# A fused attention and two-expert-layer kernel: the attention stage's gate matmuls split into two column tiles and moved ahead of the query transposes

### What does this kernel compute?

```python
# attention: local window of 16 and block maxima/means of 32 tokens
scores_all = np.concatenate([scores_l_m, scores_s], axis=-1)      # masked local, block summaries
a = np.exp(scores_all - scores_all.max(-1, keepdims=True))
a = a / (a.sum(-1, keepdims=True) + 1e-09)
x = np.matmul(a, np.concatenate([v, v_sum], axis=2))              # -> x: (3072, 512)
# first expert layer
skip_score = x @ w_skip                       # w_skip (512)
logits = x @ w_gate                           # w_gate (512, 8)
y = gate_w * (relu(x @ w1[e]) @ w2[e])        # e = argmax(logits), where skip_score > 0
x = x + y
# second expert layer: logits = x @ w2_gate (512, 8); tokens taken by experts of capacity 384
```

### What was edited?

The gates of a tile are computed as two groups of 64 tokens: for each chunk, two matmuls with 64 loaded columns each, which write partitions 0 to 63 and 64 to 127 of the same bank. The call stands directly behind attend, and the turn of the next queries, which stood between the two, now stands behind the gates.

```diff
+                to = lg_last if t == NT - 1 else lg
                 for c in range(C):
-                    last = mm(lg_last if t == NT - 1 else lg, xT_att[t % 2][:, c, :], gate_weights[:, c, :], start=(c == 0), stop=(c == C - 1),
-                              skip_group_check=True)
+                    for x in range(2):
+                        r = slice(x * QH, (x + 1) * QH)
+                        last = mm(to[r, :], xT_att[t % 2][:, c, r], gate_weights[:, c, :], start=(c == 0), stop=(c == C - 1),
+                                  skip_group_check=True)
                 last.then_inc(s.gates_done, 1)
...
                     attend(g - 1)
-                if g % 2 == 0 and g // 2 + 2 < NT:
-                    turn_queries(g // 2 + 2)
                 if g % 2 == 0 and g >= 4:
...
                     gates(g // 2 - 2)
+                if g % 2 == 0 and g // 2 + 2 < NT:
+                    turn_queries(g // 2 + 2)
                 if g == HT + 1:
                     gates(NT - 1)
```

### Where does the old version spend its time?

The page is one execution under the profiler, slowest core; times in us unless marked ns, Lnnn a source line. Parts: engine busy times, 40 slices in busy tenths (PEclk is TensorE's granted clock), DMA queues, the critical chain, the costliest instruction groups (busy, mean ns, idle before and its releaser), DMA issues.

```text
span 795.8 us, 14663 instructions
## 1 busy us (share of the span) xinstructions
PE 733.4 (92%) x5014; PEld 499.3 (63%) x5014; DVE 352.6 (44%) x1458; ACT 211.7 (27%) x661; POOL 186.4 (23%) x248
## 2 busy tenths in 40 slices
PE   4789999998899999996289999999999999999995
PEld 3779898987767877883165555555545546454552
DVE  5577877786112111215765627365373645500000
ACT  3578787881111111110011111111102111121210
POOL 7375656631111111111010202102020020220000
PEclk8799999998899999998559999999999999999998
DMA  9999996695782558401060606125070330761001
GB/s 225 214 205 229 242 243 149 169 266 200 253 326 61 196 218 312 163 8 10 24 229 24 257 13 241 51 79 199 13 265 26 137 143 14 266 226 66 26 1 40
DMA packets 130487, 119.94 MB, mean 151 GB/s; under 512 B 95875, under 2 KB 95875, under 8 KB 130241
## 3 DMA queue, kind: packets, MB, share of 16 engines
q1 hardware_dynamic: 115312, 87.71, 36.2%
q10 hardware_dynamic: 9360, 15.47, 6.4%
q0 software_dynamic: 5760, 16.03, 5.6%
HBM read 105.95 MB, written 16.50 MB: 154 GB/s over the span
## 4 chain that ended last, share of the span: by engine, by line
PE 82%; DVE 7%; DMA 3%; POOL 2%; issue 2%; SPq 2%; ACTq 0%; POOLq 0%; ACT 0%; DVEq 0%
PE bank L1200 22%; PE bank L1215 21%; PE bank L1081 9%; PE bank L1098 9%; PE bank L922 4%; PE bank L1133 3%; PE bank L944 3%; PE bank L932 2%; PE bank L966 2%; PE bank L1162 2%; POOL scratch L694 1%; PE bank L909 1%; PE bank L956 1%; DMA weights<-in_v 1%; PE bank L1061 1%
## 5 line engine op out<-in xcount | busy, mean ns | idle before, releaser
L1200 PE MATMUL bank<-scratch,weights 128*128 128x384 f32 x512 | 176.8, 497 | 0.1
L1215 PE MATMUL bank<-weights,scratch 128*128 128x512 f32 x384 | 175.2, 600 | 0.0
L1200 PEld LDWEIGHTS bank<-scratch,weights 128*128 128x128 f32 x512 | 94.0, 191 | 63.1 <-issue 9.5
L1215 PEld LDWEIGHTS bank<-weights,scratch 128*128 128x128 f32 x384 | 69.6, 190 | 70.7 <-issue 68.4
L1291 ACT ACTIVATE scratch<-shared,neg_max 128x120 f32<-128x120 f32 x192 | 73.5, 387 | 31.4 <-DVE neg_max L1445 24.5
L1396 ACT ACTIVATE scratch<-bank 128x384 f32<-128x384 f32 x64 | 31.5, 492 | 152.6 <-PE bank L1200 152.6
L1081 PEld LDWEIGHTS bank<-mix,weights 128*128 128x128 f32 x512 | 61.9, 199 | 5.4 <-issue 5.4
L1081 PE MATMUL bank<-mix,weights 128*128 128x128 f32 x512 | 62.8, 283 | 1.8 <-DVE mix L1680 1.8
L694 POOL TENSOR_TENSOR scratch<-scratch,row_inv 128x480 f32<-128x480 f32 x48 | 47.3, 986 | 70.5 <-DVE row_inv L1455 69.9
L859 POOL DMA_INDIRECT out<-scratch,idx x24 | 24.4, 1015 | 148.7 <-ACT scratch L1402 146.9
L1098 PE MATMUL bank<-weights,mix 128*128 128x512 f32 x128 | 58.2, 597 | 0.0
(11 more groups left out here) (249 smaller groups left out, 948.4 us busy)
## 6 DMA issues: line engine op xcount, KB each, us to landing
weights<-in_moe_w SPq DMA_DIRECT2D x20, 2048.0 KB, 7.9
scratch<-in_moe_w SPq DMA_DIRECT2D x8, 2048.0 KB, 15.5
weights<-in_moe_w ACTq DMA_DIRECT2D x16, 512.0 KB, 5.3
mix<-in_v SPq DMA_DIRECT2D x40, 192.0 KB
rows<-row SPq DMA_DIRECT2D x24, 264.5 KB, 3.6
scratch<-in_q SPq DMA_DIRECT2D x24, 256.0 KB, 4.8
weights<-in_k SPq DMA_DIRECT2D x21, 256.0 KB, 5.3
weights<-in_v ACTq DMA_DIRECT2D x24, 192.0 KB, 4.0
```

The source lines that it names most:

```text
L1200: last = mm(hb2[f % 2][:, 0:CAP], w1_sb[odd][:, c, f * P:(f + 1) * P], xT2[odd][:, c, :], start=(c == 0), stop=(c == C - 1), skip_group_ch ...
L1215: last = mm(yb2[c % 2][:, :], hT2[odd][:, f, c * P:(c + 1) * P], w2_sb[odd][:, f, :], start=(f == 0), stop=(f == FC - 1), skip_group_check ...
```

### How long did it take before?

| | |
|---|---|
| median of 3 runs | 796.81 us (794.62 to 797.87) |
| profiled execution: time, span | 797.83 us, 795.8 us |
| TensorE matmul busy | 733.4 us (92% of the span) |
| TensorE weight load busy | 499.3 us (63%) |
| VectorE, ScalarE, GpSimd busy | 352.6, 211.7, 186.4 us |
| line 966 (gates): matmuls, loads | 23.4 us, 23.2 us, 192 instructions each |
| mean granted TensorE clock | 0.95 |

### What did the forecast say?

The prediction took TensorE to bound attention: 0.41 us less per tile over 23 tiles gives 9.5 us, minus about 2 us coming back leaves 7.5 us, so 796.8 - 7.5 = 789.3 us, range 785.5 to 795.

### Did it help?

The kernel now needs 1.1% less time.

| | before | changed |
|---|---|---|
| median of this comparison | 797.87 us (794.62 to 800.11) | 789.29 us (788.3 to 790.13) |
| ratio | | 0.9894, 95% interval 0.9865 to 0.9923 |
| the same kernels, a second comparison | 799.28 us | 787.71 us, ratio 0.9852 (0.9822 to 0.9881) |
| TensorE matmul busy, load busy | 733.4, 499.3 us | 716.7, 483.8 us |

The change takes 8.6 us in the first comparison and 11.6 us in the second: it is faster by 1.1 to 1.5%.

What follows compares the result with a forecast made beforehand.

Steps and rivals of the forecast that it cites:

- TensorE sets the pace of attention: Attention stage: TensorE busy 19.95 of 20 us between 100 and 120 us, so gate time saved moves attention's end.
- The gates cost 0.85 us a tile: TensorE queue, attend to attend: 3.42 us with turn and gates, 2.57 us with only a turn.
- sixteen narrow matmuls would cost 0.44 us: Gates on TensorE: 64-column loads start every 0.027 us as attend's do, 0.41 us less per tile.
- The place matters: Gates directly behind attend should not pay again the 0.17 us of idle that stands before attend's loads.
- About 2 us of the 9.5 come back: Attention: TensorE may wait for ScalarE, GpSimd or DMA, and gates wait earlier for turned keys; about 2 us off 9.5.
- The 7.5 us in all: Whole kernel: net gain of 7.5 us after the deduction, 796.8 to 789.3 us.
- The way to the other side: Gates' narrow loads do not overlap, plus 0.17 us shape change per tile: 801 us; slower by over 0.5%, chance 0.05.

### Why was the prediction right?

- **TensorE sets the pace of attention.** Right. With the gate matmuls done twice, attend to attend went from 2.95 back to 3.42 us and the kernel took 795.0 us instead of 789.3 or 787.7: of 10.6 us added to TensorE's queue 5.7 to 7.3 reached the end.
- **The gates cost 0.85 us a tile, sixteen narrow matmuls would cost 0.44 us.** Right: 0.42 us (2.95 us from attend to attend with gates, 2.53 without), and sixteen loads span 0.55 us as attend's do. This is the main cause of the outcome: 8 wide loads started 0.111 us apart although only 17 columns streamed; 16 narrow ones, alternating between two column tiles, start 0.027 us apart on average, since a load of 64 columns takes its tile 0.058 us and both tiles go at once. The step from attend to attend shrinks by 0.47 us a tile (3.42 to 2.95), where 0.41 was forecast; that is some 10.8 us in 23 tiles instead of 9.5.
- **The place matters, because entering column tiles costs idle time.** Right, and worth more than was said: 0.17 us of idle stand before the gates when the queries' turn is between, and the whole detour costs 0.35 us a tile (3.30 instead of 2.95 us from attend to attend). With the split alone the kernel took 793.35 us, about half of the gain. With the new place alone the attends stayed as far apart (3.41 us), and the kernel took 795.06 us, 0.26% less than before, for a reason that isn't known.
- **About 2 us of the 9.5 come back.** Under-sized: nearer 4 us came back. From the eighth attend to the end of attention the changed kernel takes 121.9 us instead of 128.4, 6.5 us less, where the gates of 22 tiles at 0.47 us would give 10.3. TensorE waits longer for GpSimd's scaled rows (7.9 against 5.7 us at its loads), and ScalarE waits 3.5 to 5.0 us for stores of rows, where it had hardly waited. Neither is the cause by itself. With the block sums on GpSimd cut finer the kernel took 790.42 us beside 787.71, and the stalls moved to the next groups. With a third row buffer ScalarE's wait vanished, TensorE waited 3.0 us at its matmuls for queries, and the kernel took 791.0 us. What lies behind both, the DMA engines or the chain of exponentials, stays open.
- **The 7.5 us in all.** Measured 8.6 and 11.6 us. That the number came out so near is in part luck: attention gave 6.5 us, and the rest came from outside the stretch where TensorE's work was changed. In the traces it lies behind attention, 2.6 us on average, where the same matmuls ran at another granted clock: 32 matmuls of the first expert in 5.37 us instead of 6.76, the first ten of the second layer in 3.49 us instead of 5.45. In the first trace of the kernel before the granted clock was 0.50 from 204 to 208 us, during those 32 matmuls; in the changed kernel's it was 0.64 from 200 to 204 us and 1.00 from 204 to 208 us (0.50 is 1.2 GHz, 1.00 is 2.4 GHz). A third trace of the kernel before has 5.24 and 3.50 us, so the better level does not need the change. Whether the new place makes it more frequent stays open: two kernels with the new place, whose attention stage from the eighth attend on was as long as before (127.7 and 128.5 us), were 0.26% and 0.22% faster than the kernel before, about 2 us, while the kernel before against itself gave 1.0002. What picks the level in one execution was not found.
- **The way to the other side.** That narrow loads would not overlap and cost 801 us: refuted. Even with eight loads in a row kept in one column tile, the sixteen started 0.045 us apart on average (0.058 within a tile), and the kernel took 791.5 us.

### What carries over to other kernels?

Where a matmul has a wide stationary side and few streaming columns, look at how far apart its loads start: 128 columns 0.111 us, two tiles of 64 columns 0.027 us, four of 32 columns 0.008 us here. Let consecutive matmuls go to different column tiles. Splitting pays most beside other work of the same tile width, since each detour from the whole array and back took 0.35 us; with that detour about half of the gain was left. Before trusting a gain of 2 us in one profile, look whether the same matmuls far from the change ran at the same clock and whether an early wait for memory was as long, and time the unchanged kernel against itself.

### What did the runs show of the hardware?

- In float32 and at a granted clock of 1.00, a load took its column tile 0.111 us for 128 columns, 0.058 us for 64 and 0.030 us for 32, and different column tiles went side by side. So the average distance between loads fell by about four with each halving of the width: 0.111 us, 0.027 us (two tiles), 0.008 us (four). When the sixteen loads of 64 columns went to one tile first and then to the other, the average was 0.045 us.
- The Trainium skill's page "TensorE: Matmul & The Clock Gate" (The mechanism, in its part on packing) says that a weight load overlaps a matmul in flight only when the row group differs. The records here don't agree: all these loads use the same 128 rows, and a narrow load starts at 104.740 us inside a matmul recorded from 104.710 to 104.920. Whole loads do so too, one at 104.864 us inside a matmul from 104.780 to 105.043 (the ends of matmuls are modelled). The page "TensorEngine Tiling (Array Packing)" (Instruction Overhead) gives about 60 cycles of overhead for each matmul; the 32 matmuls with 17 columns in four tiles, 0.008 us apart on average, do not agree with a cost of that kind in sequence.
- A change of width has its price too: from 64 to 32 columns the next loads started 0.61 us after attend's first instead of 0.46.
- One and the same kernel runs 32 identical matmuls in 5.24 or 6.76 us, and ten in 3.50 or 5.45 us, by the clock granted in that execution.
- One and the same kernel waited 1.55 or 4.69 us at the same place for a transfer of queries.
